# A first down projection turned round and added up in three banks, with preparation from the start of a stage

## The chip, the cores and the metric

The kernel runs on one core of one Trainium2 chip. The metric is the device time of one execution in microseconds (us); lower is better. Engine names are those of the profile: PE is TensorE's matmuls, PEld its weight loads, DVE is VectorE, ACT is ScalarE, POOL is GpSimd, SP is SyncE (here it only issues DMAs, and "SPq" is its queue).

## What is computed

Three layers follow one another. All arithmetic is float32.

```python
# 1: attention with a decaying state, batch 4, 8 heads, 768 steps, head size 40
for t in range(768):
    y[:, :, t] = einsum('bhd,bhde->bhe', r_t, state)
    Sa = einsum('bhde,bhe->bhd', state, a_t)
    state = state * w_t[..., None, :] - Sa (x) b_t + v_t (x) k_t
x = y.transpose(0, 2, 1, 3).reshape(3072, 320)
# 2: first expert layer, 320 -> 2048 -> 320
x = (relu(x @ w_in) ** 2) @ w_out
# 3: four experts, 320 -> 1024 -> 320 each
p = probs / (probs.sum(-1, keepdims=True) + 1e-9)
out = sum over e of p[:, e:e+1] * (relu(x @ w1[e]) @ w2[e])
```

## The kernel before, in words

**Phase A, attention.** The 768 steps are cut into chunks of 64, and a stage j (12 of them, `NJ`) does two chunks (c = 0, 1) for two of the four batch items (`x`) and all heads. Inside a chunk the recurrence is a triangular system. Its matrix comes from `scan`, `reciprocal`, `scale` (DVE), `turn_kb` and `scores` (PE, evicted by ACT and DVE) into the tile `LM`. SP saves its 32x32 diagonal blocks to DRAM (`scores` of the SP part, L1167) and loads them back one block per partition (`lanes`, L1175, tile `LN`); ACT copies a block's rows (`own`, L912, tile `LU`); POOL inverts them in 30 rounds of two small operations (`invert`, L1089 and L1091) and turns the result (L1098, tile `LT`); SP saves both to DRAM (`save`, L1180 and L1181) and brings them back (`bring`, L1191 and L1195, tiles `LM` and `XZ`); PE works out the off-diagonal corner (`corner_first` L443/L445, `corner_last` L459/L461) with ACT copies behind each (L919, L927). Only then can the stage start: `right_sides` (L477 and on), `solve`, `update`, `attend`, `output`, twice.

**Phase B, first expert layer.** 6 blocks of 512 tokens times 8 units of 256 hidden columns are 48 groups g. A group has pieces: `up` (8 matmuls of 512 columns, L592, for one 128-row slice f of the hidden units), then `square`: ACT relu into `RL` (L992) and square into `GH` (L998), DVE relu times value into `GF` (L800), POOL `GL = GF - GH` (L1104), the low part of the square; and `down` (L600): hidden rows are the stationary operand and the weights (320 columns) move, 12 matmuls per 128-token tile, so two tiles of 12 per piece pair; DVE adds each tile's bank to `XA` (`gather`, L811 and L814). Weights are split into a high and a low float32r part once (`presplit`, units 0 to 7 in stages 0 and 1), kept in DRAM and streamed again by SP for every group (L1223 `U1B`, L1228 `U2B`). `x` of a block is loaded (`load_x`) and split (`split_x`, L789 and L791).

**One order for all engines.** A function `order(...)` is run once for every engine with that engine's part of each step. It calls `between()` 16 times a stage; from stage 2 on `between()` also runs `fill()`, which makes the next piece of phase B. Each `between()` of a stage also runs one part of `invert(j + 1)`, after the piece, at calls 1 to 8. So POOL's inversion and its low parts of the squares stand in one fixed order. Phase A uses PSUM banks 0 to 3 (`banks_a`), phase B banks 4 to 7 in turn (`banks_b`). What is left of phase B after stage 11 runs alone ("the tail"); there PE also turns the stored result of a finished block (`turn_x2`, L636 to L639, four tiles a block, blocks 0 to 2), ACT and DVE split it into `XC_hi`, `XC_lo`, `XC_tail`.

**Phase C, four experts.** 48 steps of 32 `up` matmuls (L592) and 48 `down` matmuls (L600); blocks 3 to 5 of the result are turned in its first three steps (L680 to L683).

Of the kernel before, what the change touches and what calls it, by code (L numbers as in the profile page):

```python
# [12 lines left out]
C = 64  # L13
# [16 lines left out]
class Banks:  # L30
# [9 lines left out]
    def take(self):  # L40
        i = self.first + self.at % self.count
        self.at += 1
        return i


def build(nc, consts, w, a, kb, rv, vn, wb, wc, probs, out):
# [8 lines left out]
    with ctx:  # L55
# [41 lines left out]
        inverse_dram = nc.dram_tensor("inverse_scratch", [NJ, 64, HALF, HALF], F32).ap()  # L97
        turned_dram = nc.dram_tensor("turned_scratch", [NJ, 32, HALF, 2, HALF // 2], F32).ap()
        x_dram = nc.dram_tensor("x_scratch", [NS, DM, BT], F32).ap()
        x2_dram = nc.dram_tensor("x2_scratch", [NS, 128, NB, DM], F32).ap()  # L100
        w1b_dram = nc.dram_tensor("w_in_split_scratch", [UNITS, 128, 2, 3 * UB_F], F32).ap()
        w2b_dram = nc.dram_tensor("w_out_split_scratch", [UNITS, 128, 2, UB_N - 3 * UB_F], F32).ap()
# [4 lines left out]
        U2B = [sb(sbm, f"U2B{i}", [128, 2, UB_N - 3 * UB_F], F32R) for i in range(2)]  # L107
# [6 lines left out]
        XA = sb(sbm, "XA", [128, NB, DM])  # L114
# [3 lines left out]
        GH = [sb(sbm, f"GH{i}", [128, 2, BT], F32R) for i in range(2)]  # L118
        GL = [sb(sbm, f"GL{i}", [128, 2, BT], F32R) for i in range(2)]
# [4 lines left out]
        K2 = DM - 256  # L124
# [3 lines left out]
        XC_tmp = sb(ctx, "XC_tmp", [128, 128], F32R)  # L128
        XS = sb(ctx, "XS", [128, NB, DM])
# [70 lines left out]
        acc_b = sem("acc_b")  # L200
# [3 lines left out]
        turned = sem("turned")  # L204
        turned_hi = sem("turned_hi")
        turned_lo = sem("turned_lo")
# [20 lines left out]
        LAG = 6  # L227
        CHUNKS_INV = [(1, 5), (5, 9), (9, 13), (13, 17), (17, 21), (21, 25), (25, 28), (28, 31)]
# [4 lines left out]
        def order(load_first=nothing, load_last=nothing, scan=nothing, reciprocal=nothing, scale=nothing,  # L233
                  turn_kb=nothing, scores=nothing, lanes=nothing, own=nothing, invert=nothing, save=nothing,
                  bring=nothing, corner_first=nothing, corner_last=nothing, right_sides=nothing, solve=nothing,
                  update=nothing, attend=nothing, output=nothing, load_raw=nothing, presplit=nothing, load_x=nothing,
                  split_x=nothing, up=nothing, down=nothing, square=nothing, gather=nothing, stream_up=nothing,
                  stream_down=nothing, end_a=nothing, unit_first=nothing, load_xs=nothing, turn_x2=nothing):


            made = 0
# [1112 lines left out]
```

## Time and profile before

| what | us |
|---|---|
| median of three runs (lowest to highest) | 1696.27 (1689.01 to 1697.73) |
| the profiled execution: device time | 1688.94 |
| its span, first to last instruction | 1687.1 |
| PE busy | 1422.0 (84%) |
| PEld busy | 1258.0 (75%) |
| DVE, ACT, POOL busy | 708.0, 444.5, 487.6 |

The device time is 1.8 us more than the span. A busy share counts pipelined matmuls up to their modelled ends, so it says when PE had work, not how well it ran. Times inside the trace are counted from the first instruction. The first `right_sides` matmul of stages 0 to 11 starts at 94.3, 154.8, 215.7, 287.6, 355.3, 424.6, 492.7, 563.2, 632.0, 704.4, 771.7 and 836.3 us; the last piece of stage 11 ends at 882.7, phase C's first matmul starts at 982.2.

### The profile page before, as it was taken

How to read it: one execution, taken by the hardware profiler on the slowest of the kernel's cores; microseconds unless marked ns; L12 is line 12 of the kernel's file. 1: busy time of each engine (PE TensorE's matmuls, PEld its weight loads, DVE VectorE, ACT ScalarE, POOL GpSimd, SP SyncE). 2: the span in 40 equal slices, each digit the busy share in tenths (PEclk: the TensorE clock that was granted, in tenths of full speed). 3: DMA queues.
4: the chain of work that ended last, by engine and by line, in shares of the span. 5: the costliest groups of instructions: out<-in, count | busy, mean ns of one | idle time of the engine just before them, and what ended most of it. 6: DMA issues, size and time to landing. Idle time of an engine off the chain costs nothing.

```text
span 1687.1 us, 38699 instructions
## 1 busy us (share of the span) xinstructions
PE 1422.0 (84%) x16824; PEld 1258.0 (75%) x16824; DVE 708.0 (42%) x1064; ACT 444.5 (26%) x805; POOL 487.6 (29%) x868
## 2 busy tenths in 40 slices
PE   2055558977979878889796999999999999999999
PEld 2055547866867667677685888989999999999988
DVE  6152534734636546363244543333333333333333
ACT  0032223332433323324233433211212121212111
POOL 0562534735627446274323201010101010101000
PEclk9995659988989889898898999999999999999999
DMA  5267675575665846747444520000000000000001
GB/s 145 67 192 200 193 213 132 150 209 139 197 163 153 219 107 196 188 121 206 108 146 178 211 98 35 1 35 1 35 1 35 1 35 1 35 1 1 1 35 59
DMA packets 174793, 178.91 MB, mean 106 GB/s; under 512 B 136608, under 2 KB 139680, under 8 KB 173600
## 3 DMA queue, kind: packets, MB, share of 16 engines
q1 hardware_dynamic: 174624, 176.44, 36.4%
q8 instruction: 133, 2.18, 0.6%
q14 instruction: 36, 0.29, 0.1%
HBM read 145.20 MB, written 31.20 MB: 105 GB/s over the span
## 4 chain that ended last, share of the span: by engine, by line
PE 58%; POOL 19%; SPq 8%; DMA 6%; issue 5%; DVE 2%; ACT 1%; POOLq 0%; DVEq 0%; ACTq 0%
PE bank L592 28%; PE bank L600 25%; POOL LU L1091 8%; POOL PROD L1089 8%; SPq L1191 3%; POOL GL L1104 3%; DMA turned_scratch<-LT 2%; SPq L1180 1%; SPq L1195 1%; DMA LN<-blocks_scratch 1%; DMA XRAW<-x_scratch 1%; DMA XZ<-turned_scratch 1%; POOL LT L1098 1%; SPq L1181 1%; PE bank L459 1%
## 5 line engine op out<-in xcount | busy, mean ns | idle before, releaser
L600 PE MATMUL bank<-UC,HH 128*128 128x320 f32 x1536 | 345.7, 309 | 0.0
L592 PE MATMUL bank<-XC_hi,UC 128*128 128x512 f32 x768 | 270.4, 392 | 0.0
L600 PEld LDWEIGHTS bank<-UC,HH 128*128 128x128 f32 x1536 | 258.6, 188 | 2.2 <-issue 0.3
L1054 ACT ACTIVATE HH<-bank 128x512 fp32r<-128x512 f32 x192 | 114.7, 598 | 543.0 <-PE bank L592 542.9
L876 DVE SCALAR_TENSOR_TENSOR HL<-bank,HH 128x512 fp32r<-128x512 f32 x192 | 132.7, 692 | 255.3 <-ACT HH L1054 255.3
L600 PE MATMUL bank<-UC,HL 128*128 128x320 f32 x768 | 236.9, 308 | 0.0
L1104 POOL TENSOR_TENSOR GL<-GF,GH 128x512 fp32r<-128x512 f32 x96 | 125.9, 1315 | 348.1 <-DVE GF L800 346.3
L1113 POOL TENSOR_TENSOR UC<-RAWC,UC 128x2816 fp32r<-128x2816 f32 x8 | 50.0, 6251 | 522.0 <-ACT UC L1015 522.0
L600 PE MATMUL bank<-U2B,GH 128*128 128x320 f32 x768 | 189.0, 318 | 3.0 <-issue 1.9
L1089 POOL TENSOR_TENSOR PROD<-LN,LU 128x30 f32<-128x30 f32 (+4 forms) x360 | 145.7, 405 | 146.9 <-ACT LU L912 122.3
L592 PE MATMUL bank<-XB_hi,U1B 128*128 128x512 f32 x384 | 157.4, 452 | 23.5 <-DVE XA L814 18.7
L592 PEld LDWEIGHTS bank<-XC_hi,UC 128*128 128x128 f32 x768 | 144.1, 188 | 31.1 <-issue 0.2
L855 DVE SCALAR_TENSOR_TENSOR X<-bank,P,X 128x320 f32<-128x320 f32 x168 | 92.6, 551 | 171.5 <-PE bank L600 171.5
L1091 POOL TENSOR_TENSOR LU<-LU,PROD 128x30 f32<-128x30 f32 (+4 forms) x360 | 150.9, 419 | 28.2
L800 DVE SCALAR_TENSOR_TENSOR GF<-bank,RL 128x512 f32<-128x512 f32 x96 | 65.7, 685 | 214.3 <-ACT RL L992 206.9
L592 PE MATMUL bank<-XC_lo,UC 128*128 128x512 f32 x384 | 150.7, 392 | 0.0
L600 PEld LDWEIGHTS bank<-UC,HL 128*128 128x128 f32 x768 | 144.1, 188 | 1.9
L600 PEld LDWEIGHTS bank<-U2B,GH 128*128 128x128 f32 x768 | 131.4, 188 | 7.3 <-issue 4.1
L443 PE MATMUL bank<-XZ,LM 32*32 32x32 f32 x384 | 21.9, 232 | 130.3 <-DMA XZ<-turned_scratch 130.3
L443 PEld LDWEIGHTS bank<-XZ,LM 32*32 32x32 f32 x384 | 20.6, 147 | 132.8 <-issue 132.8
L592 PE MATMUL bank<-XC_tail,UC 128*128 128x512 f32 x384 | 119.5, 392 | 0.0
L600 PE MATMUL bank<-U2B,GL 128*128 128x320 f32 x384 | 118.4, 308 | 0.0
(113 smaller groups left out, 2550.2 us busy)
## 6 DMA issues: line engine op xcount, KB each, us to landing
U1B<-w_in_split_scratch SPq DMA_DIRECT2D x48, 768.0 KB, 4.9
U2B<-w_out_split_scratch SPq DMA_DIRECT2D x48, 640.0 KB, 5.8
RAWC<-in_wc SPq DMA_DIRECT2D x8, 1408.0 KB, 6.0
KBT<-in_kb SPq DMA_DIRECT2D x24, 416.0 KB
RV<-in_rv SPq DMA_DIRECT2D x24, 416.0 KB
VU<-in_vn SPq DMA_DIRECT2D x24, 320.0 KB
LN<-blocks_scratch SPq DMA_DIRECT2D x24, 256.0 KB, 4.6
w_in_split_scratch<-U1B SPq DMA_DIRECT2D x8, 768.0 KB, 4.5
```

The source lines that it names most:

```text
L443: even = pe.matmul(bank[i1][96:128, cols], lm[64:96, x, 0, g, HALF:C], XZ[64:96, x, g, :], start=True, stop=True)
L592: t = pe.matmul(bank[i][:, :], lhs, rhs, start=n == 0, stop=n == len(pairs) - 1)
L600: t = pe.matmul(bank[i][:, 0:DM], g[:, f, cols], wt, start=f == 0 and n == 0, stop=f == n_f - 1 and n == 2)
L800: dve.scalar_tensor_tensor(out=GF[f][:, :], in0=bank[i][:, :], scalar=0.0, in1=RL[f][:, :], op0=ALU.max, op1=ALU.mult).then_inc(gf_b, 1)
L855: dve.scalar_tensor_tensor(out=X2[:, tile, :], in0=bank[i][:, 0:DM], scalar=P[:, tile, e:e + 1], in1=X2[:, tile, :], op0=ALU.mult, op1=ALU ...
L876: dve.scalar_tensor_tensor(out=HL[step % 2][:, f, :], in0=bank[i][:, :], scalar=0.0, in1=HH[step % 2][:, f, :].bitcast(F32), op0=ALU.max, ...
L1054: act.activation(HH[step % 2][:, f, :], bank[i][:, :], ACT.Relu).then_inc(hh_c, 1)
L1089: step(pool.tensor_tensor(prod, LN[:, r:r + 1, r + 1:HALF].broadcast_to([128, n_s, n_t]), LU[:, 0:n_s, r:r + 1].broadcast_to([128, n_s, n_ ...
L1091: step(pool.tensor_tensor(LU[:, 0:n_s, r + 1:HALF], LU[:, 0:n_s, r + 1:HALF], prod, ALU.add))
L1104: pool.tensor_tensor(GL[g % 2][:, f, :], GF[f][:, :], GH[g % 2][:, f, :].bitcast(F32), ALU.subtract).then_inc(gl_b, 1)
L1113: pool.tensor_tensor(UC[n][:, 1, :], RAWC[:, :], UC[n][:, 0, :].bitcast(F32), ALU.subtract).then_inc(unit_lo, 1)
L1191: sp.dma_start(LM[j % 3][rows, x, par, :, cols], inverse_dram[j, to].rearrange("g s t -> s g t")).then_inc(inv_back, 16)
```

## The change

- **Down projection turned round** (phase B). The weights are now the stationary operand and 512 tokens move: `down(at)` handles one 128-row slice of hidden units with 8 matmuls of 512 columns and adds into banks 5, 6 and 7, which stay open over all 16 slices of a block. Bank 7 holds the last 64 output rows twice, from high weights and from low weights. DVE's adds (`gather`, `XA`) are gone. At a block's end ACT and DVE copy the three banks to `XT`, SP stores it. The result is then already turned, so `turn_x2` and PE's transposes are gone; `split_xs` (ACT and DVE) adds the two halves and splits.
- **One bank for `up` in phase A** (bank 4), five after it (`widen`). `GH` and `GL` are three single slices instead of two pairs.
- **Order of a stage.** The inversion of stage j+1 begins at the end of stage j-1 (`own(j + 2)` and two parts before `corner_last(j + 1)` of stage j), its six other parts stand at calls 0 to 5 ahead of the piece; `save` before call 9, `bring` before 11, `lanes` of the next before 12, `own` before 15, `corner_first` before 14 as before. Preparation (`scan` to `scores`) moves to the stage's first half. Fills begin at call 8 of stage 2 (was 6).
- **Who issues.** The streamed weights are issued by ACT, behind `square`. SP's loads and stores are fewer and placed anew; `presplit` of units 0 to 3 moves ahead of stage 0.
- **Scratch layouts.** Saved inverses are written as one contiguous run per partition; reading back takes 32 and 16 floats a run. `LM` has its parity dimension ahead of `x`, so blocks of both items go in one DMA.

```diff
-        LAG = 6
+        LAG = 8
 def fill():
-    issue(made); evict(made); made += 1
+    n = made; made += 1
+    if n < 2 or n < N_PIECES - 2 and n % 2 == 0:
+        at = n if n < 2 else n // 2 + 1
+        up(at)
+        square(at)
+    else:
+        down((n - 3) // 2 if n < N_PIECES - 2 else n - N_PIECES // 2)
 def between():
+    if following and step < len(CHUNKS_INV) - 2:
+        invert(j + 1, step + 2)
     if j == 2 and step >= LAG or j > 2:
         fill()
-    if following and 1 <= step <= 8:
-        invert(j + 1, step - 1)
...
+                if ahead:
+                    own(j + 2)
+                    for part in range(2):
+                        invert(j + 2, part)
                 if following:
                     corner_last(j + 1)
...
+            def down(at):          # PE
+                g, f = divmod(at, 2)
+                blk, u, n = g // UNITS, U2B[g % 2], at % (2 * UNITS)
+                hi, lo = GH[at % 3], GL[at % 3]
...
+                if n == 0 and blk:
+                    pe.wait_ge(x2_ready, 3 * blk)
+                pe.wait_ge(gl_b, at + 1)
+                pe.wait_ge(gh_b, at + 1)
+                for piece in range(2):
+                    w_hi, w_lo = (u[:, f, at:at + 128] for at in (piece * 128, DM + 64 + piece * 128))
+                    for m, (lhs, rhs) in enumerate(((w_hi, hi), (w_hi, lo), (w_lo, hi))):
+                        pe.matmul(bank[5 + piece][:, :], lhs, rhs[:, :], start=n == 0 and m == 0, ...)
+                tail = u[:, f, 256:DM + 64]
+                for m, rhs in enumerate((hi, lo)):
+                    t = pe.matmul(bank[7][:, :], tail, rhs[:, :], start=n == 0 and m == 0, ...)
...
+            def square(at):        # ACT, after RL and GH
+                if f == 1 and g + 2 < NG:
+                    act.dma_start(U1B[g % 2], w1b_dram[(g + 2) % UNITS]).then_inc(u1_loaded[g % 2], 16)
+                if f == 0 and g >= 2:
+                    act.dma_start(U2B[g % 2], w2b_dram[g % UNITS]).then_inc(u2_loaded[g % 2], 16)
...
+            def split_xs(blk):     # DVE
+                dve.wait_ge(xs_loaded, 80 * (blk + 1))
+                dve.tensor_tensor(XS[:, 2, :], XS[:, 2, :], XS[:, 3, :], ALU.add).then_inc(xs_summed, 1)
+                dve.wait_ge(xc_hi, 2 * blk + 2)
+                dve.tensor_tensor(XC_lo[:, :, cols], XS[:, 0:2, :], XC_hi[:, :, cols].bitcast(F32), ALU.subtract)
...
             def save(j):
-                    sp.dma_start(inverse_dram[j, :, half:HALF:2], LU[own_rows(half), :, :])
-                    sp.dma_start(turned_dram[j, :, :, half], LT[half * 64:half * 64 + 32, :, :])
+                    sp.dma_start(inverse_dram[j, half], LU[own_rows(half), :, :])
+                    sp.dma_start(turned_dram[j, half], LT[half * 64:half * 64 + 32, :, :])
```

## Rows read from the trace of the kernel before

**Rows 1.** The page: its first line, and the granted TensorE clock in 40 slices.
```profile
span 1687.1 us, 38699 instructions
...
PEclk9995659988989889898898999999999999999999
```

**Rows 2.** Windows: length, then busy (count) of PE, PEld, DVE, ACT, POOL; clock, DMA share, GB/s.
```profile
0.00:94.30 94.30, 18.02 (x417) 16.18 (x417) 31.40 (x32) 8.33 (x16) 24.64 (x71) 1.00 0.45 115
94.30:154.80 60.50, 34.56 (x914) 32.87 (x915) 29.60 (x34) 18.25 (x34) 29.68 (x63) 0.74 0.62 184
154.80:215.70 60.90, 35.05 (x913) 33.35 (x913) 29.23 (x34) 18.37 (x34) 30.22 (x63) 0.58 0.72 213
215.70:287.60 71.90, 49.56 (x984) 42.68 (x985) 29.09 (x37) 20.28 (x38) 32.05 (x68) 0.74 0.58 155
...
563.20:632.00 68.80, 56.18 (x1074) 48.09 (x1073) 35.45 (x50) 22.32 (x42) 35.43 (x71) 0.90 0.61 158
...
836.30:882.70 46.40, 46.40 (x801) 40.82 (x800) 19.05 (x34) 17.16 (x32) 9.32 (x8) 1.00 0.42 134
882.70:982.20 99.50, 83.52 (x468) 72.64 (x469) 48.17 (x88) 37.12 (x77) 31.80 (x21) 0.93 0.50 179
982.20:1028.40 46.20, 46.20 (x255) 37.78 (x254) 22.19 (x48) 19.36 (x49) 6.24 (x1) 1.00 0.29 106
```

**Rows 3.** Waits of PE, 287.6 to 836.3 us (stages 3 to 10): total, times, longest.
```profile
PE bank L443 <- DMA XZ<-turned_scratch: 72.1, 8, 11.2
PE bank L564 <- DVE GM L766: 7.8, 5, 1.7
```

**Rows 4.** The chain that ended last, 480 to 560 us: start, duration, what.
```profile
502.17 2.04 PE bank L592 x8
...
539.13 1.10 POOL LT L1098
...
542.29 4.25 DMA turned_scratch<-LT
...
551.86 1.97 DMA XZ<-turned_scratch
555.99 3.71 PE bank L592 x8
```

**Rows 5.** Windows: stage 7 from its first matmul to its last before `corner_first`.
```profile
563.20:613.40 50.20, 47.37 (x929) 41.21 (x928) 34.27 (x48) 18.66 (x36) 34.14 (x70) 1.00 0.56 156
```

**Rows 6.** The chain that ended last, in phase C.
```profile
1100.47 7.47 PE bank L592 x32
1107.94 7.04 PE bank L600 x48
```

**Rows 7.** Groups of instructions by line: busy, mean ns, idle before and its releaser.
```profile
L1104 POOL TENSOR_TENSOR GL<-GF,GH 128x512 fp32r<-128x512 f32 x96 | 125.9, 1315 | 348.1 <-DVE GF L800 346.3
L912 ACT ACTIVATE LU<-LN 64x512 f32<-64x512 f32 x24 | 15.0, 624 | 29.4 <-DMA LN<-blocks_scratch 29.1
L927 ACT ACTIVATE LM<-bank 32x512 f32<-32x512 f32 x24 | 14.1, 588 | 8.0 <-PE bank L461 7.4
```

**Rows 8.** Windows of POOL on tile `LU`: inversions of stages 0 and 1.
```profile
44.40:72.00 27.60, 22.61 (x63) 1.00 0.03 6
95.40:130.10 34.70, 29.68 (x63) 0.91 0.57 185
```

**Rows 9.** DMA landing times of tile `LN`, all stages.
```profile
DMA to landing us min/median/max: 3.4/4.6/7.7
```

**Rows 10.** Window of PE: the transposes of one block (one of six).
```profile
918.40:921.60 3.20, 3.20 (x22) 1.00 0.62 230
```

**Rows 11.** The tail: PE's longest wait, 882 to 983 us.
```profile
PE bank L592 <- DVE XA L814: 15.6, 1, 15.6
```

**Rows 12.** The tail: one row of DVE's timeline.
```profile
895.49 5.25 DVE L789 TENSOR_TENSOR XB_tail<-XRAW,XB_tail 64x512 fp32r<-64x512 f32 x1 [11.44 <-ACT XB_tail L984]
```

**Rows 13.** DMA landing times of tile `U2B`, 905 to 975 us.
```profile
DMA to landing us min/median/max: 3.8/4.0/6.2
```

More of the change, by code:

```diff
@@ L225, in build @@
         N_CHUNKS = 2 * NJ
-        LAG = 6
-        CHUNKS_INV = [(1, 5), (5, 9), (9, 13), (13, 17), (17, 21), (21, 25), (25, 28), (28, 31)]
+        LAG = 8
+        N_PIECES = 4 * NG
+        CHUNKS_INV = [(1, 5), (5, 9), (9, 13), (13, 17), (17, 21), (21, 24), (24, 27), (27, 31)]
         def nothing(*_):
             pass
[L233 to L238, printed above, removed]
-            made = 0
-            def evict(i):
-                g, k = divmod(i, 4)
-                if k < 2 and g < NG:
-                    square(g, k)
-                elif k >= 2 and g:
-                    gather(g - 1, k - 2)
-            def issue(i):
-                g, k = divmod(i, 4)
-                if k < 2 and g < NG:
-                    up(g, k)
-                elif k >= 2 and g:
-                    down(g - 1, k - 2)
-                if k == 2 and g + 2 < NG:
-                    stream_up(g + 2)
-                if k == 0 and 2 <= g < NG:
-                    stream_down(g)
@@ new lines, in order @@
+        def order(load_decays=nothing, load_keys=nothing, load_last=nothing, scan=nothing, reciprocal=nothing,
+                  scale=nothing, turn_kb=nothing, scores=nothing, save_blocks=nothing, lanes=nothing, own=nothing,
+                  invert=nothing, save=nothing, bring=nothing, corner_first=nothing, corner_last=nothing,
+                  right_sides=nothing, solve=nothing, update=nothing, attend=nothing, output=nothing,
+                  store_y=nothing, load_raw=nothing, presplit=nothing, first_streams=nothing, load_x=nothing,
+                  split_x=nothing, up=nothing, down=nothing, square=nothing, end_a=nothing, unit_first=nothing,
+                  load_xs=nothing, split_xs=nothing):
+            made = 0
@@ L326, in stage @@
                     turn_kb(j + 2, 1)
+                store_y(j, 0)
+                between()
+                right_sides(j, 1)
+                between()
+                if ahead:
+                    scores(j + 2, 1)
                 if following:
@@ L382, in order @@
             split_x(NS - 1)
[L383 to L388 removed]
+            left = N_PIECES - made
+            for n in range(left):
+                if n % 8 == 0 and n < 32:
+                    load_xs(n // 8)
+                if n % 8 == 4 and 8 < n < 32:
+                    split_xs(n // 8 - 1)
                 fill()
@@ L1260, in unit_first @@
                 sp.dma_start(P[:, :, :], probs).then_inc(p_loaded, 16)
-            order(load_first=load_first, load_last=load_last, scores=scores, lanes=lanes, save=save, bring=bring,
-                  output=output, load_raw=load_raw, presplit=presplit, load_x=load_x, gather=gather, stream_up=stream_up,
-                  stream_down=stream_down, unit_first=unit_first, load_xs=load_xs)
+            order(load_decays=load_decays, load_keys=load_keys, load_last=load_last, save_blocks=save_blocks,
+                  lanes=lanes, save=save, bring=bring, store_y=store_y, load_raw=load_raw, presplit=presplit,
+                  first_streams=first_streams, load_x=load_x, down=down, unit_first=unit_first, load_xs=load_xs)
             for blk in range(4, NS):
```

504 lines of the change are left out of this document (249 added, 255 removed).

## The prediction, made before the result was known

> **What bounds the kernel now.** I read the page's clock line first [rows 1]: full speed in phase C, less in phase A, 5 and 6 of 10 in two slices early on. Then come windows by stage, PE's waits and the chain. Phase C [rows 2] is PE busy for the whole of each window: there only PE work counts. Phase A is not. Its eight full stages 3 to 10 last 548.7 us together (287.6 to 836.3), 68.6 each, while stage 11, which has no inversion to wait for, is PE busy all its 46.4 us [rows 2]. PE's waits in the eight stages are nearly one wait: 72.1 us, eight times 9.0, ahead of `corner_first`, until the inverse is back from DRAM [rows 3]. The chain shows what is in it [rows 4]: POOL ends the inversion at 540.2, the save lands at 546.5, the loads at 553.8, and PE resumes, 14 us after POOL's end, of which its last pieces cover only a part. The wait has a second price: the eight matmuls behind it took 3.71 us, the same eight without a wait 2.04 [rows 4], and the window's granted clock is 0.90 where the same stage up to the wait has 1.00 [rows 2, 5]; stages 0 to 2 have 0.58 to 0.74 [rows 2]. So a stage is a loop through ACT, POOL, SP and DMA (own, invert, save, bring, corners), and the change lets that loop start before the stage does.
>
> **Stages 3 to 10.** First, what a stage costs PE alone. Stage 7 up to `corner_first` is 50.2 us with 47.4 busy [rows 5]. The other 18.6 of its 68.8 hold the wait (9.8) and 1.7 of slow matmuls plus about 0.7 of slow corner matmuls; 6.4 of work are left. 47.4 + 6.4 = 53.8. The new `down`: 12 matmuls of 320 columns at 7.04 / 48 = 0.147 make 1.76 us, 8 of 512 at 7.47 / 32 = 0.233 make 1.87 [rows 6]; 8 pieces a stage, +0.9: 54.7. DVE loses two adds a piece and is not the bound (35.5 busy in 68.8) [rows 2].
>
> Then, what is late next. (a) ACT, at the stage's end, now copies own(j+2) (2 x 0.62) between the `square` of the piece at call 14 and the two `LM` copies (2 x 0.59) [rows 7], with one DMA issue before (SP's 12 of `bring` take 5.3 us, 0.44 each) [rows 4]; relu and square at about 0.62 as well, issue, own and copies come to 4.1 us and about 0.5 of semaphore time against 1.0 of corner_last and 1.9 of `down`: 1.7 us that `right_sides` waits. If LN is late it is more, (c). (b) The small DVE waits (2.8 idle in stage 7) [rows 5]: preparation now crowds the first half and one bank for `up` needs `GF` before the next `up`; a `down` and an attention step lie between, so I keep 2.1 of them. Together 58.5 a stage, 468 for eight: **-80.7**. Bounds: 54.7 with nothing late (-111) and 65 if the loop sets the period (-29).
>
> (c) The loop itself, from own to the next own: own 1.3; 30 rounds and the turning, 27.6 us alone and 34.7 beside DVE's work [rows 8]; I take 34.7, as preparation is put beside it; three low parts in between at 1.3 [rows 7], 3.9; save 6.3 and bring 5.3 as before [rows 4]; the blocks' load, two issues 0.9 and landing 4.6 [rows 9]. Sum 57.0, with LN at its 7.7 maximum 60.1. The saves are now contiguous, which may take some 2 us off. It is as long as my stage, so it has no slack; it is why the value is not nearer 54.7.
>
> Why an inversion takes 27.6 or 34.7: the Trainium skill (SBUF — State Buffer, Who interferes with whom) says that VectorE instructions with two SBUF inputs lock GpSimd's reads out of a port pair for the whole instruction. The trace agrees in kind (7.1 us more beside DVE's work) [rows 8]. By that rule the new order, with scale and inversion in the same half of a stage, keeps the slower figure.
>
> **Stages 0 to 2 and before.** Stages 0 and 1 (121.4 us) [rows 2] have no pieces and are the loop: 1.3 + 34.7 + 5 (save) + 5.3 + 5.5 = 52 for stage 1; stage 0 finds its inversion already begun during the corner work ahead of it, some 5 us: 47. Sum 99: **-22.8** (bounds 0 and -40). Ahead of stage 0 (94.3) [rows 2] the first blocks leave some 5 us earlier, since their save no longer queues behind the keys' loads, but four `presplit` units now share ACT, DVE and the DMA queue with the first inversion and save: **-4** (+5 to -15). Stage 2 (71.9): two pieces fewer (-4), the end wait gone (-9) [rows 3], but `split_x` of block 0 still waits for its load behind the first weight streams: **-13** (0 to -24).
>
> **Stage 11**: 8 x 0.11, **+0.9**.
>
> **Tail and phase C.** The transposes of one block take 3.20 us of PE [rows 10]; three blocks go from the tail, three from phase C: -9.6 each. ACT and DVE take over the split; in the tail and in phase C they are less than half busy [rows 2]. The tail (99.5) is 40 pieces both times (two of the old 42 were empty). Now 40 x 1.87 = 74.8. Its wait of 15.6 [rows 11] is because ACT and DVE sit in `unit_first` and `split_x` (DVE's 5.25 us row ends at 900.7) [rows 12]; that order stays. PE can now do 5 pieces (9.3 us) before `down` needs a `GL` made behind it, but must then wait for relu, GF and GL: until 900.7, plus 1.3 for the split's second half, 0.7 GF, 1.3 GL [rows 7] and 0.3 between them, 21.6 us after stage 11's end: a wait of 12. 86.8 in all, with the transposes: **-12.7** (-27 if nothing waits). The opposite danger: `U2B` is issued by ACT 1.6 us after `up` ends and needed four pieces (7.4) after, which leaves 5.8 against 4.0 median, 6.2 maximum [rows 13]: at most 0.4 x 10 = 4 us, +5 with the bank evictions at block ends. Phase C: **-9.6** (its PE rows have no wait to fill it).
>
> **Sum.** -80.7 - 22.8 - 4 - 13 + 0.9 - 12.7 - 9.6 = -141.9. From the span of 1687.1: 1545.2, with the 1.8 around it 1547. The profiled execution (1688.94) is at the low end of the three runs, 0.4% under their median; I give 1550 for a median.
>
> **Rivals.**
> *The loop stays the bound.* In its favour: my loop (57.0) is already nearly my stage, and DMA share in a stage is 0.61 of 68.8 us [rows 2], which is 0.72 of 58.5; the weight loads now stand in a second queue, so SP's small save and bring transfers no longer run ahead or behind them but among them. If save, bring and LN each land 2.5 us later, a stage is 65: 1547 + 51.7 = 1599. Against it: the savings' packets become fewer and longer. The Trainium skill (DMA: Bandwidth & Descriptors, Issuing engines are not separate DMA queues) has it that DMAs from scalar and sync run on the same 16 engines and interleave, and that a second issuer saves only issue time; this trace, with one queue, cannot show it.
> *The idle time moves inside the stage.* With one bank, `up` cannot start before DVE has emptied it; DVE has scale, reciprocals and x's split in line ahead. 1.2 us at each of 8 `up`s gives 8 x 8 x 1.2 = 77: 1624. Against it: the old stage 7 had only 2.8 idle with the same DVE operations and more [rows 5].
> *Slower than before.* ACT waits in order: own(j+2) stands ahead of the corner copies, so a late LN holds the next stage. SP reaches `lanes` behind save_blocks (which waits for DVE's scores), keys and 12 loads. It decides when LN lands x us after ACT asks: 8 x = 142, x = 18. At 20 us late: 1707. LN's worst landing is 7.7 [rows 9], so SP itself would have to stand in a wait.
>
> **Chances.** Forecast 0.76 (its own range 1510 to 1585, from the bounds of stages 0 to 2 and of the waits in a stage), loop 0.15 (1585 to 1615), idle moved 0.06, slower 0.03. The range for 8 in 10 is 1508 to 1608. A difference under 0.5% (8 us) cannot be told from none here. Faster 0.96, same 0.01, slower 0.03.
>
> **What would show it.** Right: no wait of PE at `corner_first` in stages 3 to 10; a stage of 57 to 60 us with granted clock near 1.00; a wait of 1 to 2 us at the first `right_sides` matmul on ACT's `LM` copy; stages 0 and 1 near 50 with POOL nearly always at work; phase C 695 us; `down` pieces of 1.87; the tail's one wait of about 12. Wrong: the wait at `corner_first` still over 3 us (loop); many waits of `up` for `GF` or of turn_kb for `KBT` (idle moved); ACT's own waiting on LN by more than 5 us (slower); waits for `U2B`.

## The result, and the profile after

The changed kernel takes 1613.74 us (median of 4 runs, 1611.28 to 1623.80) beside 1695.45 for the kernel before on the same chip: ratio 0.9537, 95% interval 0.9496 to 0.9578. It is faster, but by 82 us and not by the 146 that I forecast, and it lies above my range (1508 to 1608). The likeliest case did not come; the rival "the loop stays the bound" did, a little dearer than I had priced it. The profiled execution took 1623.8 us, its span is 1621.9; I compare it with the forecast span of 1545.2. It is the slowest execution of its kernel, 10 us above the median, so a part below may be off by its share of that.

The page of the changed kernel, its first line and the granted clock (answers to [rows 1]):

```profile
span 1621.9 us, 37258 instructions
...
PEclk9997559998998989899989999999999999999999
```

Its windows by stage, with the columns of [rows 2]: ahead of stage 0, stages 0, 1, 2, stage 7.

```profile
0.00:93.00 93.00, 17.98 (x417) 16.16 (x417) 46.58 (x50) 15.46 (x25) 39.46 (x102) 1.00 0.74 226
93.00:151.50 58.50, 38.18 (x914) 36.34 (x914) 20.02 (x28) 15.66 (x30) 15.68 (x37) 0.90 0.50 140
151.50:208.80 57.30, 36.69 (x913) 34.98 (x913) 26.00 (x33) 15.58 (x30) 27.75 (x63) 0.56 0.52 143
208.80:271.90 63.10, 53.33 (x978) 45.30 (x979) 29.14 (x34) 20.38 (x38) 33.30 (x67) 0.69 0.65 177
531.30:597.20 65.90, 56.42 (x1042) 45.49 (x1042) 29.36 (x35) 22.06 (x42) 36.32 (x72) 0.92 0.62 166
```

Laid against the forecast, part by part (us):

| part | before | forecast | after | after less forecast |
|---|---|---|---|---|
| ahead of stage 0 | 94.3 | 90.3 | 93.0 | +2.7 |
| stages 0 and 1 | 121.4 | 98.6 | 115.8 | +17.2 |
| stage 2 | 71.9 | 58.9 | 63.1 | +4.2 |
| stages 3 to 10 | 548.7 | 468.0 | 508.3 | +40.3 |
| stage 11 and tail | 145.9 | 134.1 | 143.7 | +9.6 |
| phase C | 704.9 | 695.3 | 698.0 | +2.7 |

More than half of the miss is in stages 3 to 10. The window over them (columns of [rows 2]):

```profile
272.00:780.00 508.00, 451.21 (x8176) 363.07 (x8174) 225.43 (x267) 184.33 (x346) 290.60 (x567) 0.93 0.64 177
```

PE is busy for 451.2 us where I had 8 x 54.7 = 437.6, and idle for 57.1 where I had 30.4. So of the 40.3 us, 26.7 are waiting and 13.6 are slower matmuls, at a clock of 0.93. Waits of PE there in the changed kernel, from 272 to 780 us (total, times, longest; answer to [rows 3]; L476 is `corner_first`, L510 the first `right_sides` matmul, L625 `up`):

```profile
PE bank L476 <- DMA XZ<-turned_scratch: 43.6, 8, 9.2
PE bank L510 <- ACT LM L947: 4.4, 8, 0.7
PE bank L539 <- issue: 4.1, 2, 2.4
PE bank L625 <- DVE XB_lo L819: 2.6, 4, 0.7
...
PE bank L446 <- DVE KBT L742: 0.4, 1, 0.4
```

The wait that I had taken away is still there, 5.5 us a stage, over the 3 us that I had named as the sign of the rival. The window from stage 7's first matmul to its last before `corner_first` (answer to [rows 5]) has PE busy all the time; up to there nothing in this stage is late:

```profile
531.30:576.50 45.20, 45.20 (x881) 37.00 (x883) 25.68 (x32) 16.39 (x32) 33.50 (x69) 1.00 0.54 155
```

What PE waits for is in SP's timeline from the inversion's end, 565.05 us (start, duration, instruction, count). It answers to [rows 4], and should be read as a queue:

```profile
565.08 0.47 SPq L1205 DMA_DIRECT2D inverse_scratch<-LU  x1
565.59 0.60 SPq L1206 DMA_DIRECT2D turned_scratch<-LT  x1
566.23 2.05 SPq L1205 DMA_DIRECT2D inverse_scratch<-LU  x1
568.32 0.60 SPq L1206 DMA_DIRECT2D turned_scratch<-LT  x1
568.97 2.36 SPq L1191 DMA_DIRECT2D blocks_scratch<-LM  x4
571.42 3.48 SPq L1167 DMA_DIRECT2D KBT<-in_kb  x2
575.00 1.27 SPq L1218 DMA_DIRECT2D LM<-inverse_scratch  x2
576.31 1.50 SPq L1220 DMA_DIRECT2D XZ<-turned_scratch  x1
...
585.23 0.60 SPq L1220 DMA_DIRECT2D XZ<-turned_scratch  x1
585.92 1.13 SPq L1200 DMA_DIRECT2D LN<-blocks_scratch  x2
```

The save's four issues end at 568.9. Then SP issues the next stage's blocks and keys, 5.9 us, and only then begins `bring`, whose 12 issues last from 575.0 to 585.8. The blocks' load goes out behind all of it. The chain that ended last goes on from there (start, duration, what):

```profile
585.23 2.19 DMA XZ<-turned_scratch
587.41 0.25 issue
587.66 0.23 PE bank L476
589.57 3.73 PE bank L625 x8
593.32 0.61 ACT RL L1013
594.01 0.34 ACT GH L1019
594.41 0.14 issue
594.59 0.60 issue
595.19 0.63 ACT LU L932
```

`own` (L932) waits here not for the blocks but for its place in ACT's order, behind the square of the piece that follows `corner_first`, whose eight matmuls again take 3.73 us, as 3.71 in [rows 4]. On the mean of seven inversions the blocks have landed 23.6 us after the inversion's end, and `own` starts at 27.2. So in the changed kernel the loop closes through `bring`, `corner_first`, the slow piece and its square, and not through the blocks' load.

The table sums up these paths, one row a kernel, each from one execution's trace: the length of stages 3 to 10; then means over the inversions of stages 4 to 10. "inv" is from own's start to the inversion's end. The columns behind it count from that end: bring's first issue, the length of its issues, the start of `corner_first`, the next `own`; "idle" is PE's idle time right before `corner_first`. The kernels with a name are the experiments below.

| kernel | stages 3-10 | inv | bring from | bring lasts | corner | next own | idle |
|---|---|---|---|---|---|---|---|
| before | 548.7 | 44.9 | 6.3 | 5.8 | 13.8 | 24.2 | 8.7 |
| after | 508.3 | 36.9 | 7.6 | 11.2 | 20.7 | 27.2 | 5.9 |
| e1_bring_first | 512.3 | 36.7 | 6.1 | 8.9 | 19.4 | 28.8 | 2.4 |
| e2_own_early | 495.7 | 38.1 | 8.1 | 11.4 | 21.8 | 24.9 | 4.7 |
| e3_six_loads | 506.3 | 36.7 | 9.5 | 7.3 | 20.8 | 27.5 | 5.3 |
| e4_small_weights | 480.8 | 36.8 | 7.0 | 9.2 | 18.0 | 24.4 | 2.4 |
| e5_old_layout | 514.3 | 36.9 | 11.4 | 9.1 | 22.4 | 28.8 | 6.7 |
| e6_blocks_first | 506.0 | 48.0 | 14.6 | 8.7 | 25.2 | 16.7 | 6.1 |
| e7_old_order | 585.9 | 50.4 | 5.4 | 7.9 | 15.1 | 23.3 | 9.6 |
| e8_own_behind | 502.1 | 36.6 | 4.5 | 8.5 | 16.4 | 27.1 | 2.8 |
| e9_blocks_first_six | 488.5 | 44.9 | 15.5 | 5.7 | 23.2 | 17.4 | 4.1 |
| e10_act_blocks | 482.8 | 38.2 | 13.5 | 10.0 | 28.0 | 23.2 | 2.2 |
| e11_act_blocks_six | 459.5 | 36.5 | 11.3 | 4.3 | 23.5 | 21.4 | 0 |
| e12_sp_weights | 502.6 | 37.0 | 7.8 | 10.5 | 20.1 | 26.5 | 4.1 |
| e13_keys_last | 486.8 | 36.9 | 6.1 | 9.4 | 18.3 | 24.6 | 3.1 |
| e14_keys_last_six | 487.6 | 37.0 | 9.2 | 5.0 | 18.7 | 24.8 | 2.2 |
| e15_sp_blocks_six | 492.4 | 36.6 | 9.2 | 4.2 | 20.8 | 25.7 | 0.2 |

From own to the inversion's end and on to the next own is one turn of the loop, so "inv" and "next own" add up to a stage in every kernel, to within 1.5 us (36.9 + 27.2 = 64.1 in the changed one, where the eight stages last 63.5 each). The sum alone doesn't say who sets the pace; the idle time of PE ahead of the corner does. Where it is near 0, PE's own work or another wait does.

### The profile page after: what moved, and what is told of

Its sections match the earlier page's. It is cut to its first block, busy times and chain, and to the rows that moved or that the text cites. A ratio compares the mean times of both kernels' runs of the same rounds, so it can differ in the third digit from the quotient of the medians.

```text
span 1621.9 us, 37258 instructions
## 1 busy us (share of the span) xinstructions
PE 1414.9 (87%) x16320; PEld 1223.1 (75%) x16320; DVE 637.0 (39%) x856; ACT 438.2 (27%) x757; POOL 492.2 (30%) x868
## 3 DMA queue, kind: packets, MB, share of 16 engines
q10 hardware_dynamic: 13248, 66.33, 12.6%
## 4 chain that ended last, share of the span: by engine, by line
PE 55%; POOL 14%; SPq 11%; issue 5%; DMA 4%; DVE 2%; ACT 2%; POOLq 0%; ACTq 0%; DVEq 0%
PE bank L625 26%; PE bank L633 20%; POOL PROD L1114 5%; POOL LU L1116 5%; SPq L1218 5%; PE bank L665 3%; POOL GL L1128 2%; DMA XZ<-turned_scratch 2%; SPq L1220 2%; SPq L1191 1%; DMA U2B<-w_out_split_scratch 1%; DMA RAWC<-in_wc 1%; PE bank L669 1%; SPq L1167 1%; PE bank L478 1%
## 5 line engine op out<-in xcount | busy, mean ns | idle before, releaser
L625 PE MATMUL bank<-XC_hi,UC 128*128 128x512 f32 x768 | 270.3, 392 | 1.3 <-DVE HL L897 1.3
L1128 POOL TENSOR_TENSOR GL<-GF,GH 128x512 fp32r<-128x512 f32 x96 | 131.0, 1368 | 293.8 <-DVE GF L827 257.3
L625 PEld LDWEIGHTS bank<-XC_hi,UC 128*128 128x128 f32 x768 | 144.1, 188 | 32.6 <-DVE HL L897 1.6
L665 PE MATMUL bank<-GH,U2B 128*128 128x512 f32 x384 | 143.5, 414 | 18.8 <-POOL GL L1128 13.9
L625 PE MATMUL bank<-XB_hi,U1B 128*128 128x512 f32 x384 | 155.0, 445 | 3.4 <-DVE XB_lo L819 2.6
L625 PE MATMUL bank<-XC_lo,UC 128*128 128x512 f32 x384 | 150.7, 392 | 0.0
L625 PE MATMUL bank<-XC_tail,UC 128*128 128x512 f32 x384 | 119.5, 392 | 0.0
L476 PE MATMUL bank<-XZ,LM 32*32 32x32 f32 x384 | 21.9, 232 | 109.1 <-DMA XZ<-turned_scratch 109.1
L1013 ACT ACTIVATE RL<-bank 128x512 f32<-128x512 f32 x96 | 57.3, 597 | 220.8 <-PE bank L625 215.8
L476 PEld LDWEIGHTS bank<-XZ,LM 32*32 32x32 f32 x384 | 20.6, 147 | 113.1 <-issue 113.1
L665 PEld LDWEIGHTS bank<-GH,U2B 128*128 128x128 f32 x384 | 72.7, 189 | 36.5 <-POOL GL L1128 14.3
```

Source lines behind the costliest of these rows:

```text
L625: t = pe.matmul(bank[i][:, :], lhs, rhs, start=n == 0, stop=n == len(pairs) - 1)
L665: pe.matmul(bank[5 + piece][:, :], lhs, rhs[:, :], start=n == 0 and m == 0, stop=n == 2 * UNITS - 1 and m == 2, skip_group_check=True)
L1013: act.activation(RL[at % 2][:, :], bank[i][:, :], ACT.Relu).then_inc(rl_b, 1)
L1128: pool.tensor_tensor(GL[at % 3][:, :], GF[at % 2][:, :], GH[at % 3][:, :].bitcast(F32), ALU.subtract).then_inc(gl_b, 1)
```

## The experiments

Each ratio is to the kernel before on the same chip, with its 95% interval. The experiments ran on three chips, where the kernel before took 1692.82 to 1697.91 us, so a few us between two of them can be the chip. My theory was that the path from the inversion's end to the next `own` sets the stage; the rivals were the number of DMAs, the order on SP, the load that the weight streams put on the DMA engines, and work inside the stage.

**e1_bring_first.** `bring` stands right behind `save`.

```diff
                 if following:
                     save(j + 1)
+                    bring(j + 1)
...
-                if following:
-                    bring(j + 1)
```

> Base is the changed kernel (1613.7 us). Only SP's order differs: bring(j+1) stands right behind save(j+1), ahead of save_blocks and the two key loads. Loop theory (a full stage's period is own, inversion 36.4, SP's issues 20.2, landing 2.2, corner_first and a piece 7.1): 5.9 us of issues leave the path, the wait for the save's landing, now in the open, gives about 2.5 back, so 3.5 a stage less in ten stages, 1579 us, bring starting about 6 us after the inversion's end instead of 10. Congestion theory (the 16 DMA engines are full and stretch whatever is issued): no change, 1606 to 1622.

Measured: 1636.05 us, 0.9651 (0.9620 to 0.9682), slower than the change, and above both expectations. PE's waits, 272 to 790 us:

```profile
PE bank L509 <- ACT LM L946: 37.2, 8, 8.0
PE bank L475 <- DMA XZ<-turned_scratch: 18.7, 8, 4.0
```

The corner's wait halved, but a new wait took its place: the blocks leave later, `own` asks for them at the same place, and ACT's `LM` copies of the corner stand behind it. This is the mechanism of my "slower" rival, at 4.7 us a stage instead of 20. Both branches of the loop pass through SP; helping one at the other's cost gains nothing.

**e2_own_early.** `own` and its two inversion parts one `between()` earlier, ahead of the last piece but one.

```diff
-                between()
                 if ahead:
                     own(j + 2)
                     for part in range(2):
                         invert(j + 2, part)
+                between()
```

> Base is the changed kernel (1613.7 us). own(j+2) and the first two inversion parts stand ahead of the piece at call 14 instead of behind it. Loop theory: ACT copies own behind the XZ copies, 3.7 us earlier (the slow piece of 3.7 us and relu and square leave the loop, LN is there by then), 3.7 a stage less in ten stages, 1577 us. Congestion theory: no change, 1606 to 1622. If LN is late, ACT blocks the piece's relu and the gain is under 1 us a stage.

Measured: 1604.65, 0.9461 (0.9431 to 0.9490). The next own comes 2.3 us earlier, the inversion takes 1.2 longer (one low part more lies in it), and the stages gain 12.6 us together. So the square in front of `own` costs about 1.5 us a stage. More was not to be had, since `own` now stands at the next wait: the blocks land at 24.4 after the inversion's end and `own` starts at 24.9.

**e3_six_loads.** `bring` in 6 DMAs; for that the inverses are saved interleaved, in the layout of before.

```diff
-                    sp.dma_start(inverse_dram[j, half], LU[own_rows(half), :, :])
+                    sp.dma_start(inverse_dram[j, :, half:HALF:2], LU[own_rows(half), :, :])
...
-                    for half in range(2):
                         for h in range(2):
-                            rows = slice(rows.start + half, rows.stop, 2)
```

> Base is the changed kernel (1613.7 us). The saved inverses have the scratch layouts of the kernel before (runs of 128 and 64 bytes written), and bring is 6 DMAs over 32 partitions instead of 12. Loop theory (the number of SP issues counts): bring takes about 5 us instead of 10.9, the save lands some 2 us later, 4 a stage less in ten stages, 1573 us. Congestion theory (packets count, and this has about 3000 more a stage): same or slower, 1614 to 1635.

Measured: 1613.08, 0.9502 (0.9467 to 0.9537), no gain. `bring` is 3.9 us shorter, but begins 1.9 later, behind a slower save, and the first corner starts at 20.8, as in the changed kernel. The last load lands 20.5 us after the inversion's end in both. The count of issues alone is not what counts here.

**e4_small_weights.** Of each streamed weight tile only 64 numbers a partition are loaded; this kernel leaves out the rest of the weights.

```diff
-                    act.dma_start(U1B[g % 2][:, :, :].bitcast(F32), w1b_dram[(g + 2) % UNITS]
+                    act.dma_start(U1B[g % 2][:, 0, 0:64].bitcast(F32), w1b_dram[(g + 2) % UNITS, :, 0, 0:64]
```

> Base is the changed kernel (1613.7 us). The weights that ACT streams are cut to 64 floats per partition (32 KB instead of 768 and 640 KB), so groups from the third on multiply with old weights and that part of the output is left out. Loop theory: SP's issue count is unchanged, so bring still takes 12 x 0.6 = 7 us or more; 1 to 3 us a stage less, 1585 to 1603. Congestion theory: stalls of single issues (2.8, 2.1, 1.9 us) vanish, the wait at corner_first goes, 6 to 9 us a stage less, 1525 to 1555. Both: the tail's waits for U2B (5.0 us) go.

Measured: 1581.88, 0.9326 (0.9301 to 0.9351). `bring` falls by 2.0 us and the stages by 27.5; stage 11 and tail take 133.4. So the streams cost some 32 us in all, a little more than the first theory had, but even with almost none of them `bring` lasts 9.2.

**e5_old_layout.** Save and bring as before: interleaved save, 12 loads by batch item.

```diff
-                    for half in range(2):
+                    for x in range(2):
-                            rows = slice(rows.start + half, rows.stop, 2)
+                            to = slice(to.start + 8 * x, to.start + 8 * x + 8)
```

> Base is the changed kernel (1613.7 us). Only the scratch layouts of the inverses go back to those of the kernel before: save writes runs of 128 and 64 bytes, bring is 12 DMAs of 32 partitions with 3072 descriptors instead of 4096. Descriptor theory (bring's 11 us come from its descriptors): bring back to 6 to 7 us, saves land 1 to 2 us later, 2 to 4 us a stage less, 1575 to 1595. Count theory (12 issues stay 12): 1610 to 1620. Six loads gave 1613.1, which speaks for less than descriptor theory says.

Measured: 1624.03, 0.9581 (0.9524 to 0.9638). By the medians the old layouts are 10 us slower, above both expectations, but the intervals overlap and the chips differ, so a gain of the new ones is not shown in the time. In the trace it is two shifts that work against each other: `bring` begins 3.8 us later with the old layouts and lasts 2.1 us less.

**e6_blocks_first and e9_blocks_first_six.** On SP `save_blocks` stands ahead of `save`, then come `lanes` and `bring`; `own` stands ahead of `output(j, 1)`; e9 also with the 6 DMAs.

```diff
                     scores(j + 2, 1)
+                    save_blocks(j + 2)
                 if following:
                     save(j + 1)
+                if ahead:
+                    lanes(j + 2)
+                if following:
+                    bring(j + 1)
```

> Base is the changed kernel (1613.7 us). SP's order in a stage becomes save_blocks(j+2), save(j+1), lanes(j+2), bring(j+1), keys; own(j+2) and two inversion parts stand ahead of output(j,1). Loop theory: the loop closes at the inversion's end plus the LN load (about 8 to 12 us instead of 29), so it is 37 + 12 = 49 and PE, 51 to 52 us a full stage, is the bound with up to 3 us of wait at corner_first: stage 54 to 57 instead of 63.5, 1540 to 1565 us. Congestion theory: loads land late whoever goes first, 1600 to 1620.

> Blocks-first order together with bring in 6 DMAs over 32 partitions. If SP's issues still hold corner_first back in the blocks-first order, 2 to 4 us a stage less than it, 1520 to 1545. If PE is the bound by then, the same as it within 8 us.

Measured: 1619.82, 0.9575 (0.9542 to 0.9609), and 1592.67, 0.9421 (0.9377 to 0.9465), both far from what I had hoped of this order. The next own moves from 27.2 to 16.7, a large success that buys nothing: the save is now issued 7.2 us after the inversion's end, since SP stands in `save_blocks`'s wait for the scores, and `corner_first` starts at 25.2. What `own` gains the inversion loses, 48.0 us for 36.9: POOL meets low parts whose squares are not made yet, and waits 10.2 us for them in each inversion, where it did not wait in the changed kernel. Here 6 DMAs do help, by 27 us, some 17 of them in stages 3 to 10: `bring` begins only 0.9 us later with them and lasts 3.0 less. Its start is not covered: SP waits for the save to land in every stage of both kernels, 16.1 us in eight in e9.

**e8_own_behind.** e1 with `own` behind `corner_last`.

```diff
-                if ahead:
-                    own(j + 2)
...
                 if following:
                     corner_last(j + 1)
+                if ahead:
+                    own(j + 2)
```

> Base is bring-first (1636 us) with own(j+2) and two inversion parts behind corner_last(j+1) instead of ahead. In bring-first PE waited 37.2 us in eight stages for ACT's LM copies, which stood behind own's wait for LN. If ACT's blocking costs the time: that wait goes, 1599 to 1610. If the loop through LN costs it: own comes no earlier, the wait moves to corner_first or to POOL's low parts, 1625 to 1645.

Measured: 1613.13, 0.9531 (0.9488 to 0.9573), between the two expectations. e1's wait for `LM` is gone, so its cause is as I read it, but the next own stays at 27.1.

**e7_old_order.** The order of before (preparation in the stage's second half, inversion begun with the stage); projection, layouts and ACT's issues as changed.

```diff
-        LAG = 8
+        LAG = 6
...
+                    own(j + 1)
                 right_sides(j, 0)
-                if ahead:
-                    scan(j + 2, 0)
-                    reciprocal(j + 2, 0, 0)
                 between()
```

> Base is the changed kernel (1613.7 us) with the order of steps of the kernel before (inversion at calls 1 to 8 behind the piece, own at the stage's start, preparation spread, eight presplits in stages 0 and 1, fills from call 6); down projection turned round, ACT issuing the weights and the new scratch layouts stay. If the order made the gain in phase A: stages stay near 68 us, only the transposes (19 us) and the like are won, 1650 to 1675. If the turned projection and the layouts made it: 1610 to 1630.

Measured: 1708.21, 1.0105 (1.0060 to 1.0149): 1% slower than the kernel before, and above both expectations. So without the new order the rest of the change gains nothing, and the order is worth 94 us on top of it. Against the kernel before, the tail and phase C are 23 us shorter even so, and stages 3 to 10 are 37 us longer (585.9). The inversion takes 50.4 us there for 44.9: six low parts stand in it instead of five, and POOL waits 13.0 us in it for squares, 7.7 before. PE waits 67.6 for `XZ` in seven stages. The other half, the new order with the old projection, was not run, so what the turned projection adds under the new order is not shown.

**e12_sp_weights.** The changed kernel with the weight streams issued by SP again.

```diff
-                    act.dma_start(U2B[g % 2][:, :, :].bitcast(F32), w2b_dram[g % UNITS]
+            def square(at):        # SP
+                    sp.wait_ge(down_b, at - 2)
+                    sp.dma_start(U2B[g % 2][:, :, :].bitcast(F32), w2b_dram[g % UNITS]
```

> Base is the changed kernel (1613.7 us). The streamed weights are issued by SP again, at the same points of the order, with SP waiting for the pieces. If issue from ACT matters because it keeps SP free: SP stands in waits for pieces ahead of bring, 3 to 8 us a stage more, 1640 to 1690. If two queues only interleave on the same 16 engines and one queue would serve small transfers no worse: 1605 to 1620.

Measured: 1640.44, 0.9689 (0.9636 to 0.9742). The time is at the low end of what I expected for a loop that needs SP free, but for another reason: stages 3 to 10 are not longer than in the changed kernel (502.6 against 508.3), and the loss is in stage 11 and tail, 169.2 against 143.7. PE's waits there, 778 to 948 us, then SP's:

```profile
PE bank L625 <- DMA U1B<-w_in_split_scratch: 26.0, 3, 9.6
PE bank L665 <- ACT GH L1019: 13.2, 1, 13.2
```

```profile
SPq L1274 <- DVE XC_tail L849: 55.7, 3, 21.3
SPq L1241 <- PE bank L625: 39.1, 6, 14.0
```

L1274 loads a finished block's result, once DVE has split the one before; while SP waits there for DVE, the next weights, which could go, stand behind it. ACT as issuer of the weights does not free the loop; it lets the weights pass a queue that is blocked. The Trainium skill (DMA: Bandwidth & Descriptors, Issuing engines are not separate DMA queues) has it that a second issuer saves only issue time, since all run on the same 16 DMA engines. For the loop the trace agrees: `bring` lasts 10.5 and 11.2 us with the streams on SP and on ACT. For the tail it does not: what is saved there is a wait in order.

**e10_act_blocks and e11_act_blocks_six.** SP does `save`, `save_blocks`, `bring`, then the keys, all behind `scores(j + 2, 1)`; ACT issues the blocks' load itself, when they have landed; `own` and three inversion parts stand ahead of `output(j, 1)`. e11 adds the 6 DMAs.

```diff
+            def lanes(j):          # ACT
+                act.wait_ge(blocks_out, 64 * (j + 1))
+                act.wait_ge(inv_done, j)
+                for half in range(2):
+                    act.dma_start(LN[own_rows(half), :, :], blocks_dram[j]).then_inc(lanes_in, 16)
```

> Base is the changed kernel (1613.7 us). SP: save, save_blocks, bring, keys in a row behind scores(j+2,1); the LN load is issued by ACT behind attend(j,1), own(j+2) and three inversion parts ahead of output(j,1). Loop theory (SP's issues between the inversion's end and corner_first, and the LN load behind them, set the stage): both waits shrink, a full stage 55 to 58 instead of 63.5, 1550 to 1580 us. If the DMA engines set it: 1600 to 1620.

> The same with bring in 6 DMAs (3072 descriptors). Six loads gave nothing alone and 27 us in blocks-first order. Loop theory: 2 to 3 us a full stage less than e10 as long as corner_first waits there, 1530 to 1565; if PE is the bound in e10, the same as e10.

Measured: 1583.68, 0.9364 (0.9307 to 0.9422), 4 us above what I expected, and 1560.07 (1548.95 to 1571.14), 0.9216 (0.9140 to 0.9291), as expected. e11 is the fastest kernel of this study, some 3% below the change and 8% below before. Its trace is of its fastest execution, 11 us under the median. PE's window over stages 3 to 10 of e11, and its largest waits there:

```profile
251.60:711.10 459.50, 437.76 (x8178) 351.88 (x8178) 228.14 (x267) 185.22 (x346) 284.72 (x551) 0.98 0.74 197
```

```profile
PE bank L539 <- issue: 4.3, 2, 2.4
PE bank L446 <- DVE KBT L742: 2.7, 4, 1.6
```

No wait at `corner_first` is left, the clock is 0.98, and PE is busy 437.8 / 8 = 54.7 us a stage: the floor that I had worked out from [rows 5, 6].

**e13_keys_last and e14_keys_last_six.** The changed kernel with the keys' loads behind `lanes`; e14 also with the 6 DMAs.

```diff
                 if ahead:
                     save_blocks(j + 2)
-                if j + 3 < NJ:
-                    load_keys(j + 3, 0)
-                    load_keys(j + 3, 1)
...
                     lanes(j + 2)
+                if j + 3 < NJ:
+                    load_keys(j + 3, 0)
+                    load_keys(j + 3, 1)
```

> The changed kernel with one move: the loads of the keys of stage j+3 stand behind the blocks' loads (lanes) on SP, and no longer ahead of bring. Theory A (bring's 11 us are its 12 issues queued behind the keys' 2 x 3.5 us of issue and their transfers): bring begins 2 to 4 us earlier and lasts 8 to 9 us as it did where it stood ahead of the keys; the first corner starts 17 to 18 us after the inversion's end instead of 21, the blocks' load and own come 3 to 5 us earlier: 1570 to 1590 us. Theory B (bring is long because it shares the 16 DMA engines with the streamed weights at this place of the stage): bring still lasts 10 us or more, and only its start moves by the keys' issue time: 1590 to 1605 us.

> The kernel with the keys' loads last, and with bring in 6 DMAs of both halves (the inverses saved interleaved). If few, long DMAs help once nothing stands ahead of them, as between the two kernels with the blocks first (27 us), this is 15 to 25 us under the kernel with keys last. If bring's length is set by its descriptors, as it seemed when the 6 DMAs alone changed nothing, it equals it within 8 us.

Measured: 1595.59, 0.9393 (0.9359 to 0.9427), and 1591.00, 0.9360 (0.9324 to 0.9396). Moving the keys' two loads alone gives 18 us by the medians; `bring` begins 1.5 us earlier and lasts 1.8 less. That is both theories in part. The 6 DMAs again change little, as the second expectation for e14 had it: `bring` lasts 4.4 less, but begins 3.1 later. The interleaved save takes 1.9 us longer to issue (4.3 for 2.4), and SP waits for it to land in two stages of eight only. The last load lands at 18.0 after the inversion's end, 18.1 without them.

**e15_sp_blocks_six.** e11 with the blocks' load issued by SP, at the same place of the order.

```diff
-                for half in range(2):                                   # ACT's lanes
-                    act.dma_start(LN[own_rows(half), :, :], blocks_dram[j]).then_inc(lanes_in, 16)
```

> The fastest order (save, save_blocks, bring in 6 DMAs, then keys on SP; own and three inversion parts ahead of the last output) with one thing undone: SP issues the blocks' loads again, at the same place of the order, and not ACT. If ACT's issue is what made that order fast (SP may stand in its wait for YT or in keys when the blocks are saved): 1580 to 1600 us. If the order and the six DMAs did it: 1555 to 1572 us.

Measured: 1603.19, 0.9445 (0.9402 to 0.9487), 43 us above e11, 3 above the first expectation. ACT's wait for the blocks, then PE's for ACT's copies of the corner, 272 to 780 us:

```profile
ACT LU L932 <- DMA LN<-blocks_scratch: 58.0, 7, 11.2
```

```profile
PE bank L492 <- ACT XZ L939: 33.3, 6, 7.6
```

`own` waits 8 us a stage for the blocks' load, and the corner's copies wait behind `own`. In e11 ACT's wait for the blocks is 11.0 in seven. Two things make the blocks late, by 4.3 us a stage together. The load stands behind `bring` and the keys in SP's queue and is issued at 15.1 after the inversion's end, 3.3 us after the saved blocks have landed; in e11 that is 13.6, and 0.3. And once issued it takes longer to land: a median of 9.3 us in e15 (5.8 to 11.0) and of 6.4 in e11 (5.5 to 8.4). In the changed kernel, where the keys' loads are not right ahead of it, the median is 3.8. Whether the keys' transfers ahead in the same queue make the difference no run separates. So the order and the 6 DMAs alone are not enough: with them in place the second issuer gives 43 of e11's 54 us. What it gives without them was not run.

## Why the prediction was wrong, step by step

**(c), the loop, is the step that failed.** I took it as 57.0 us, ending when the blocks land; it was 64.1, ending behind `bring`, `corner_first` and a square. Its first half was too long: 39.9 from own to the inversion's end, 36.9 measured. Its closing term was too short: I had 6.3 + 5.3 + 0.9 + 4.6 = 17.1 from the inversion's end to the next own, and it measured 27.2. Both together are 64.1 against 57.0, and so the loop and not PE sets the stage. The 10.1 us are, in their order:

- `bring` begins at 7.6, not 6.3 (+1.3). I had put nothing of `save_blocks` and the keys between save and bring, though I named them under the third rival. e13 takes this back.
- `bring` lasts 11.2, not 5.3 (+5.9). Of this 0.5 is my reading: the twelve issues take 5.8 in the kernel before. Three causes, each of 1.8 to 2.1 when taken away alone, have a run of their own; that they add up is not shown: the new layout (9.1 in e5, without it; and 7.9 in e7 against 5.8 before, both in the old order), the keys' loads queued ahead (9.4 in e13), the weight streams (9.2 in e4). The first is in the issue itself; a load of `XZ` occupies SP's queue for (nanoseconds, least, median, most) in the kernel before and in the changed one, and the medians of the loads of `LM` are 451 and 617:

```profile
L1195 SPq DMA_DIRECT2D XZ<-turned_scratch x32: 303/451/452, 273.2 to 760.5; - x32
```

```profile
L1220 SPq DMA_DIRECT2D XZ<-turned_scratch x32: 595/600/1496, 313.2 to 767.5; - x32
```

With twelve issues at these medians, and 0.5 us between them, `bring` would last 7.9. The other 3.3 us are single long issues: 17 of 84 took over 1.2 us, none of 84 before, and 11 and 9 of 84 in e13 and e4. What holds them is open.

- The rest (+2.9) is `own`'s place behind the square of the piece behind `corner_first`. I had let the loop end when LN lands. LN lands 4.6 us after its issue starts, where I had 5.5, and `own` comes another 3.6 later, of which 1.9 is the slow piece. e2 takes 2.3 of this back.

I had written that the loop was as long as my stage and had no slack. With a loop and a stage equal to within 1.5 us, each error in the loop is a whole loss, eight times, and an error in its favour gains nothing. That weighed more than the 0.15 which I gave the rival.

**The work of a stage was right.** Where the loop is out of the way (e11), PE is busy 54.7 us a stage as forecast, and a stage is 57.4 us against 58.5; its parts are 98.1 for stages 0 and 1 (99), 60.8 for stage 2 (59), 459.5 for stages 3 to 10 (468), 138.1 for stage 11 and tail (134.1), and the span is 1547.1 against 1545.2. That is a different kernel, in its fastest execution, and it does not make the prediction right; it shows that of the sum the wait, not the work, was missed.

**(a)** 1.7 us a stage at `right_sides`: the wait exists, on the copy that I named, at 4.4 / 8 = 0.55. **(b)** 2.1 of small DVE waits: 0.4 ((2.6 + 0.4) / 8). Both were too dear, and the sum would have been further off without them. **The "idle moved" rival** did not come.

**Stages 0 and 1**, 17.2 us short, fail by the same closing term. In stage 0 the inversion has ended at 109.3, 16 us into the stage; its save is issued only 6.8 later, behind stores for which SP waits 3.9 us for DVE's `YT`, `bring` 22.2 later, and `corner_first` starts 35.5 after the inversion's end. I had 5 and 5.3 for save and bring there. With the blocks first and 6 DMAs (e9) the two stages take 101.7.

**Stage 2**, 63.1 for 59, is still slow by its clock, 0.69. Ahead of stage 0: -1.3 for my -4, within its bounds.

**Tail.** One wait of 12, I said; the longest waits from 780 to 924 us:

```profile
PE bank L665 <- POOL GL L1128: 13.9, 1, 13.9
PE bank L665 <- DMA U2B<-w_out_split_scratch: 5.0, 2, 3.5
```

The first is mine (+1.9). The second I had priced at 4 at most as a danger and left out of the sum. Landing times of `U2B`, 845 to 915 us, answer to [rows 13]; the largest is beyond the 5.8 of slack that I had counted:

```profile
DMA to landing us min/median/max: 3.9/4.0/9.9
```

With the small streams (e4) the part takes 133.4, my 134.1; its one wait there is 11.6, for ACT's `GH`. For the remaining 2.7 I have only slow matmuls behind the long wait: at 851.2 to 862.8 us the granted clock is 0.79.

**Phase C**: 698.0 for 695.3. I had it without waits, and it has two, both for DVE, which are the 2.7 us (total, times, longest):

```profile
PE bank L633 <- DVE X L872: 1.4, 1, 1.4
PE bank L625 <- DVE HL L897: 1.3, 1, 1.3
```

They come at 970 and 961 us, where ACT and DVE also split a block's result. Its pieces are as [rows 6]:

```profile
1042.64 7.04 PE bank L633 x48
1049.69 7.46 PE bank L625 x32
```

**The inversion's pace.** I had kept 34.7 for it beside DVE and three low parts, 3.9. Taken apart, 36.9 is `own` 1.3, the inversion proper 30.8 (25.9 busy in 63 instructions and 4.9 between them) and 4.9 of low parts, of which four stand in it. The 25.9 lie about midway between the 22.6 and 29.7 of [rows 8]. I had taken stage 1's row of the kernel before, but in its stages 4 to 10 the same 63 instructions are busy only 25.8 on the mean; the window of [rows 4], as in [rows 8]:

```profile
494.20:540.30 46.10, 26.46 (x63) 0.96 0.60 172
```

The Trainium skill (SBUF — State Buffer, Who interferes with whom) says that DVE instructions with two SBUF inputs contend with GpSimd's reads. By it I had kept the slower figure whole, and the trace agrees only in part: the pace lies between, while DVE is busy 225.4 us of these stages' 508.

## What to carry to other kernels

When a change frees one loop by starting it earlier, add up the new loop with every issue of the queues that it passes, at the place where the new order puts them, follow it to its true end (here `own`, and not the landing of its data), and give the loop the stage when the two sums differ by less than their error. A DMA issue that is ready but stands behind another's wait, in the same queue, costs that wait (27 us, e12); behind others' issues and transfers it costs these (18 us for the keys, e13; 43 us for the blocks, e15 against e11). Fewer DMAs gained 27 and 24 us in two orders and 1 and 5 in two others. Whether their start waits for the save does not tell these apart (it always does in e9, hardly ever in e11, e3 and e14); how far the landing of the last load moves does: 1.9 and 5.6 us earlier in e9 and e11, 0.1 at most in e3 and e14.

## What the runs showed of the hardware

- An `XZ` load of 32 KB took SP's queue 600 ns (median) in runs of 16 floats and 451 ns in half as many runs of 32. But the `LM` loads, 32 KB in 256 runs of 32 floats in both kernels, went from 451 to 617 ns too, and in e11 an `XZ` load of 64 KB, in as many runs as in the changed kernel but of 32 floats, took 492. So neither the count nor the length of the runs alone is the measure.
- Issues stall now and then. In stages 3 to 10, 13 of 412 single SP issues took over 1.2 us before and 29 of 300 after, up to 3.4 us; 6 of the 29 overlapped an issue by ACT. What the others waited for stays open.
- The 32x32 matmuls of `corner_first` took 236 ns (median) behind the wait of the changed kernel and 191 ns in e11, which does not wait.
